# K, Q and values of a tile in one row, and one refill for both

**Profiler page.** How to read it: one execution, slowest core, us unless ns; L and a number is a source line. 1 busy time by engine, 2 the same in 40 slices (tenths; PEclk the granted TensorE clock), 3 DMA queues, 4 the chain that set the end, 5 groups by cost and what they waited for, 6 DMA issues and landing times.

```text
span 1015.2 us, 16470 instructions
## 1 busy us (share of the span) xinstructions
PE 986.2 (97%) x5906; PEld 801.3 (79%) x5907; DVE 396.2 (39%) x692; ACT 325.8 (32%) x554; POOL 177.1 (17%) x125
## 2 busy tenths in 40 slices
PE   8999979999999999999999999999999999999996
PEld 7888637888888888877888888888888888888885
DVE  6587561222222222224443444434344443434332
ACT  3444421222222222223343333333333333333331
POOL 4032129200371900046000100100010000001001
PEclk9999989999999999999999999999999999999999
DMA  8899684311133521212010101100110100001001
GB/s 307 300 324 365 235 219 129 125 45 47 38 129 122 165 83 41 83 62 94 1 42 1 42 1 42 42 1 5 38 41 0 41 10 31 0 0 42 1 1 41
DMA packets 30286, 84.73 MB, mean 83 GB/s; under 512 B 4512, under 2 KB 4512, under 8 KB 30240
## 3 DMA queue, kind: packets, MB, share of 16 engines
q1 hardware_dynamic: 17488, 47.83, 14.0%
q0 software_dynamic: 8192, 29.39, 8.9%
q10 hardware_dynamic: 4560, 6.88, 1.8%
HBM read 62.54 MB, written 21.54 MB: 83 GB/s over the span
## 4 chain that ended last, share of the span: by engine, by line
PE 91%; DMA 3%; DVE 2%; issue 1%; POOL 1%; ACT 1%; SPq 0%; POOLq 0%; DVEq 0%; ACTq 0%
PE duo L822 9%; PE duo L821 9%; PE duo L823 9%; PE solo L708 4%; PE duo L692 4%; PE duo L693 4%; PE solo L710 4%; PE duo L694 4%; PE solo L709 4%; PE solo L829 4%; PE solo L831 4%; PE solo L830 4%; PE duo L829 4%; PE duo L831 4%; PE duo L830 4%; PE duo L701 2%
## 5 line engine op out<-in xcount | busy, mean ns | idle before, releaser
L821 PE MATMUL duo<-mem_r,W 128*128 128x512 f32 x384 | 153.6, 400 | 0.1
L822 PE MATMUL duo<-mem_r,W 128*128 128x512 f32 x384 | 151.9, 396 | 0.0
L823 PE MATMUL duo<-mem_r,W 128*128 128x512 f32 x384 | 151.2, 394 | 0.0
L1007 ACT ACTIVATE mem<-mem 128x512 f32<-128x512 f32 x96 | 60.7, 632 | 268.1 <-DVE mem L1336 268.1
L1339 DVE SCALAR_TENSOR_TENSOR mem<-duo,mem 128x512 f32<-128x512 f32 x96 | 66.3, 691 | 130.7 <-ACT mem L1009 130.7
L541 POOL DMA_INDIRECT out<-staging,mem x24 | 23.2, 966 | 510.6 <-DVE staging L1327 507.3
L1336 DVE TENSOR_SCALAR mem<-duo 128x512 f32<-128x512 f32 x96 | 66.3, 691 | 112.8 <-PE duo L823 112.1
L1341 DVE TENSOR_TENSOR mem_r<-mem,mem_r 128x512 fp32r<-128x512 f32 x96 | 69.6, 725 | 66.9 <-ACT mem_r L1011 66.9
L821 PEld LDWEIGHTS duo<-mem_r,W 128*128 128x128 f32 x384 | 72.5, 189 | 16.9 <-issue 0.7
L823 PEld LDWEIGHTS duo<-mem_r,W 128*128 128x128 f32 x384 | 72.1, 188 | 17.2
L822 PEld LDWEIGHTS duo<-mem_r,W 128*128 128x128 f32 x384 | 72.6, 189 | 15.4
(11 more groups left out here) (201 smaller groups left out, 1523.5 us busy)
## 6 DMA issues: line engine op xcount, KB each, us to landing
W_plain<-in_qk SPq DMA_DIRECT2D x48, 312.0 KB, 5.8
W_plain<-in_v SPq DMA_DIRECT2D x48, 260.0 KB, 5.3
staging<-in_moe_w POOLq DMA_DIRECT2D x8, 1024.0 KB, 6.8
mem<-xs SPq DMA_DIRECT2D x27, 257.0 KB, 2.7
ys<-mem ACTq DMA_DIRECT2D x26, 256.5 KB, 3.8
mem<-ys SPq DMA_DIRECT2D x6, 1026.0 KB, 5.3
staging<-in_moe_w_in POOLq DMA_DIRECT2D x4, 1024.0 KB, 6.9
staging<-in_moe_w_out POOLq DMA_DIRECT2D x4, 1024.0 KB, 5.7
```

What stands on the lines that cost most here:

```text
L821: nc.tensor.matmul(psA[f % 2], w_in_at(0, kk, f), gxh[j][:, kk, :], start=(kk == 0), stop=False)
L822: nc.tensor.matmul(psA[f % 2], w_in_at(0, kk, f), gxl[j][:, kk, :], start=False, stop=False)
L823: done = nc.tensor.matmul(psA[f % 2], w_in_at(1, kk, f), gxh[j][:, kk, :], start=False, stop=(kk == KD - 1))
```

**Old kernel.**

| | before |
|---|---|
| time, median of 3 | 1017.7 us (1015.7 to 1018.5) |
| profiled execution, its time and its span | 1016.76 us, 1015.2 us |
| TensorE matmuls busy | 986.2 us (97%) |
| VectorE, ScalarE, GpSimd busy | 39%, 32%, 17% |
| K/Q loads | 48, 312 KB each, 5.8 us from issue to landing (median) |
| value loads | 48, 260 KB each, 5.3 us |
| chain of waits by engine | PE 91%, DMA 3%, DVE 2% |
| scores of the first and the last tile (first matmul) | 6.5 us, 102.4 us |

**Computes.**

```python
for c in range(seq // 32):                      # attention, per head
    k_full = concat([mem_k, k[c*32-16 : c*32+40]])      # 8 + up to 56 keys
    v_full = concat([mem_v, v[c*32-16 : c*32+40]])
    a = softmax(q[c*32 : c*32+32] @ k_full.T / sqrt(64))
    out[c*32 : c*32+32] = a @ v_full
...
logits = x @ w_gate + modality_bias[modality_id]
e = argmax(logits); gate_w = softmax(logits)[e]
x = gate_w * (relu(x @ w1[e]) @ w2[e])          # 512 -> 1024 -> 512
...
out = elu(x @ w_in) @ w_out                     # 512 -> 2048 -> 512
```

**Modification.** The host lays V, K, Q of even heads and Q, K, V of odd heads behind each other in one row of 9,152 bytes (`SIDE` = 2,288 floats), and the areas of a buffer are arranged in the same order, so that each half of a tile is one transfer of 64 rows. Tile 0 is still loaded by four transfers. Tiles 1 to 3 wait for both kinds of zeros, tiles from 4 on for the outputs of tile g-4. The scores wait for the whole tile; the outputs no longer wait for a load (but for tile 0). The host's arrays carry the same numbers.

```diff
@@ -74,6 +74,8 @@
 V_COLS = CPT * PAIRS * (HD + 1)
 K_PITCH = K_COLS + Q_COLS
 QK_COLS = 2 * K_COLS + Q_COLS
+V_PITCH = V_COLS + QK_COLS
+SIDE = V_COLS + K_COLS + Q_COLS
 
 
 class Chain:
...
@@ -160,9 +162,10 @@
 
         in_cols = QK_COLS + 2 * V_COLS
         assert NBUF * in_cols <= RANK
-        qk_in = [W_plain[:, in_cols * j:in_cols * j + QK_COLS] for j in range(NBUF)]
-        keys_in = [W_plain[:, in_cols * j:in_cols * j + 2 * K_PITCH].rearrange("p (h c) -> p h c", h=2) for j in range(NBUF)]
-        v_win = [W_plain[:, in_cols * j + QK_COLS:in_cols * (j + 1)].rearrange("p (h c) -> p h c", h=2) for j in range(NBUF)]
+        tile_in = [W_plain[:, in_cols * j:in_cols * (j + 1)] for j in range(NBUF)]
+        qk_in = [buffer[:, V_COLS:V_COLS + QK_COLS] for buffer in tile_in]
+        keys_in = [buffer[:, V_COLS:V_COLS + 2 * K_PITCH].rearrange("p (h c) -> p h c", h=2) for buffer in tile_in]
+        v_win = [bass.AP(buffer.tensor, buffer.offset, ((RANK, P), (V_PITCH, 2), (1, V_COLS))) for buffer in tile_in]
 
 
         fixed = Area(mem, 0, MEM_COLS)
...
@@ -344,24 +347,22 @@
 
         @block.sync
         def _(sp):
-            for g in range(N_TILES):
+            for h in range(2):
+                sp.wait_ge(side_zero[h], 1)
+                sp.dma_start(qk_in[0][h:P:2, K_COLS * h:K_COLS * h + K_PITCH],
+                             qkv[0, HD * h:HD * h + HD, V_COLS * (1 - h):V_COLS * (1 - h) + K_PITCH]).then_inc(loaded[0], 16)
+            for h in range(2):
+                sp.wait_ge(value_zero[h], 1)
+                sp.dma_start(v_win[0][h:P:2, h, :], qkv[0, HD * h:HD * h + HD, K_PITCH * h:K_PITCH * h + V_COLS]).then_inc(first_values, 16)
+            for g in range(1, N_TILES):
                 j = g % NBUF
-                if g >= NBUF:
-                    sp.wait_ge(scored, g - NBUF + 1)
-                for h in range(2):
-                    if g == 0:
-                        sp.wait_ge(side_zero[h], 1)
-                    elif g < NBUF and h == 0:
-                        sp.wait_ge(keys_zero[j], 2)
-                    sp.dma_start(qk_in[j][h:P:2, K_COLS * h:K_COLS * h + K_PITCH], qk[g, HD * h:HD * h + HD]).then_inc(qk_loaded[j], 16)
-                if g >= NBUF:
+                if g < NBUF:
+                    sp.wait_ge(keys_zero[j], 2)
+                    sp.wait_ge(values_zero[j], 2)
+                else:
                     sp.wait_ge(summed, g - NBUF + 1)
                 for h in range(2):
-                    if g == 0:
-                        sp.wait_ge(value_zero[h], 1)
-                    elif g < NBUF and h == 0:
-                        sp.wait_ge(values_zero[j], 2)
-                    sp.dma_start(v_win[j][h:P:2, h, :], v[g, HD * h:HD * h + HD]).then_inc(v_loaded[j], 16)
+                    sp.dma_start(tile_in[j][h:P:2, (V_COLS + K_COLS) * h:(V_COLS + K_COLS) * h + SIDE], qkv[g, HD * h:HD * h + HD]).then_inc(loaded[j], 16)
 
 
             sp.wait_ge(first_known, 2)
...
@@ -568,7 +569,7 @@
             def score(g):
 
                 j, use = g % NBUF, g // NBUF
-                pe.wait_ge(qk_loaded[j], 32 * (use + 1))
+                pe.wait_ge(loaded[j], 32 * (use + 1))
                 if g >= 2:
                     pe.wait_ge(shifted_ready, g - 1)
                 for r in range(PAIRS):
...
@@ -609,8 +610,8 @@
 
             def outputs(g):
 
-                j, use = g % NBUF, g // NBUF
-                pe.wait_ge(v_loaded[j], 32 * (use + 1))
+                if g == 0:
+                    pe.wait_ge(first_values, 32)
                 if g >= 1:
                     pe.wait_ge(x_ready, g)
                 pe.wait_ge(probsT_ready, g + 1)
...
@@ -1384,13 +1385,13 @@
         at = [P * t + CHUNK * c for c in range(CPT + 1)]
         k_w.append(np.concatenate([x for n in at[:CPT] for x in (k_pad[:, :, n:n + CHUNK], mem_k)] + [k_pad[:, :, at[CPT]:at[CPT] + HALO]], axis=2))
     k_w = np.stack(k_w, axis=2).reshape(BATCH, PAIRS, 2, TPB, K_ROW, HD).transpose(0, 3, 2, 5, 1, 4).reshape(N_TILES, 2, HD, K_COLS)
-    qk = np.stack([np.concatenate([k_w[:, 0], q_t[:, 0]], axis=2), np.concatenate([q_t[:, 1], k_w[:, 1]], axis=2)], axis=1)
     v_w = np.stack([np.concatenate([v_pad[:, :, CHUNK * n:CHUNK * n + CHUNK], mem_v, v_pad[:, :, CHUNK * n + CHUNK:CHUNK * n + WIN]], axis=2) for n in range(n_chunks)], axis=2)
     v_w = np.pad(v_w, ((0, 0), (0, 0), (0, 0), (0, 0), (0, 1)), constant_values=1.0)
-    v_w = v_w.reshape(BATCH, PAIRS, 2, TPB, CPT, KEYS, HD + 1).transpose(0, 3, 2, 5, 4, 1, 6).reshape(N_TILES, P, V_COLS)
+    v_w = v_w.reshape(BATCH, PAIRS, 2, TPB, CPT, KEYS, HD + 1).transpose(0, 3, 2, 5, 4, 1, 6).reshape(N_TILES, 2, HD, V_COLS)
+    qkv = np.stack([np.concatenate([v_w[:, 0], k_w[:, 0], q_t[:, 0]], axis=2), np.concatenate([q_t[:, 1], k_w[:, 1], v_w[:, 1]], axis=2)], axis=1)
     modality = modality.reshape(N_TILES, P).T
     modality_bias = np.broadcast_to(modality_bias[None], (P, N_MOD, E))
-    return {"qk": qk.reshape(N_TILES, P, Q_COLS + K_COLS), "v": v_w, "moe_modality_id": modality, "moe_modality_bias": modality_bias}
+    return {"qkv": qkv.reshape(N_TILES, P, SIDE), "moe_modality_id": modality, "moe_modality_bias": modality_bias}
 
 
 def kernel(**inputs):
```

More of the change, by code:

```diff
@@ L144, in program @@
 def program(nc, args, out, dram, mem, mem_r, W_plain, W, staging):
-    qk, v, modality, w_gate, modality_bias, w1, w2, w_in, w_out = args
+    qkv, modality, w_gate, modality_bias, w1, w2, w_in, w_out = args
     xs, ys = dram["xs"], dram["ys"]
@@ L262, in program @@
         psR = [duo[1][:, 0, :], duo[1][:, 1, :], solo[0][:, :], solo[2][:, :]]
-        qk_loaded = [sem(f"qk_loaded{j}") for j in range(NBUF)]
-        v_loaded = [sem(f"v_loaded{j}") for j in range(NBUF)]
+        loaded = [sem(f"loaded{j}") for j in range(NBUF)]
+        first_values = sem("first_values")
         keys_zero = [sem(f"keys_zero{j}") for j in range(NBUF)]
@@ L1357, in build @@
 def build(nc, args, out):
-    (qk, v, modality, w_gate, modality_bias, w1, w2, w_in, w_out) = args
+    (qkv, modality, w_gate, modality_bias, w1, w2, w_in, w_out) = args
     dram = {
@@ L1370, in build @@
         program(nc, args, out, dram, mem, mem_r, parts[0], W, staging)
-_INS = ["qk", "v", "moe_modality_id", "moe_w_gate", "moe_modality_bias", "moe_w1", "moe_w2", "moe2_w_in", "moe2_w_out"]
+_INS = ["qkv", "moe_modality_id", "moe_w_gate", "moe_modality_bias", "moe_w1", "moe_w2", "moe2_w_in", "moe2_w_out"]
 def _laid_out(np, q, k, v, mem_k, mem_v, modality, modality_bias):
```

**Outcome.** Slower: a run takes 0.60% more time than it did.

| | before | after |
|---|---|---|
| time, median of 6 runs each | 1017.05 us (1015.7 to 1018.59) | 1022.24 us (1020.31 to 1025.55) |
| ratio, 95% interval | | 1.0060 (1.0041 to 1.0080) |
| profiled execution, its time and its span | 1016.76 us, 1015.2 us | 1021.23 us, 1019.3 us |
| scores of tile 1 start | 11.46 us | 12.85 us |
| outputs of tile 13 start | 66.23 us | 67.44 us |

The changed kernel is slower by some 0.5%: the medians lie 5.2 us apart, and the ratio, with its interval, is 1.0060 (the quotient of these two medians is 1.0051). The profiled executions place the loss: the last tile of attention is 4.8 us later, and from there on the two traces differ by less than 1 us in length (906.2 us before, 905.6 us after, from those outputs to the end of the span).

What follows compares the result with a forecast made beforehand. TensorE (3.73 us per tile) and the input loads were taken to run at almost the same pace in attention, with DMA engines full beside scatters. 1017.7 + 1 (start) + 2.8 (waits beside scatters) = 1021.5 us, range 1016.5 to 1028.

Steps and rivals of the forecast that it cites:

- Both terms of the sum: Attention: 1 us lost at the start plus 2.8 us for waits beside the scatters, added to 1017.7 us.
- The start: Scores of tile 1, begun at 11.53 us before, must wait for zeroed values and 0.53 MB more: 1 us later.
- The stretch with scatters beside the loads: Attention with full DMA engines: a backlog of 3 to 4 us, absorbed by the old lead; 2 to 3 us become waits.
- The price of a load in the quiet stretch: Attention without scatters: about 2 us plus 3.3 us for 1.17 MB at 350 GB/s, fitting the 7.5 us lead.
- the loss did reach the end: After attention: everything hangs on its last tile, so a loss in attention goes to the end one for one.
- It takes away lead: K and Q of tile g: Attention loads: K and Q issued two tile times before their scores (7.5 us) instead of three (11.2 us).
- The change removes half of the load issues, which limited nothing: Attention loads: half of the issues go, which limited nothing; rows become 9.2 KB long.
- The other side: Attention loads: longer rows make full DMA engines a few per cent faster, removing present input waits; about 1016 us.

Runs made afterwards that it cites:

- The late request alone: Kernel before, four transfers per tile; only K/Q loads of tile g wait for the outputs of g-4 instead of its scores: 1018.3 us beside 1017.59, ratio 1.0003.

**Why the prediction was right, and where it was not.**

**Main cause.** In the changed kernel the scores of a tile need all of its 1.17 MB, and all of it is asked for only two tile times ahead. The waits of TensorE for loads rose from 1.6 to 8.8 us. With these two waits alone put into the kernel before, four transfers as ever, it took 1.0106 of its time, more than the 1.0060 of the change. The late request alone took 1.0003 and the scores' wait for the values alone 1.0028.

**The forecast was slower by 3.8 us, to 1021.5 us; the medians lie 5.2 us apart, at 1022.24 us.** Both terms of the sum were real, and both came out larger than forecast.

**The start, forecast at 1 us.** The scores of tile 1 came 1.4 us later (12.85 us against 11.46), since they need the values too: with both waits but four transfers, K and Q asked for as early as before, they still came at 12.61 us. With tiles 1 to 3 loaded by four transfers, and their scores waiting for K and Q alone, they came at 10.77 us. What was left out is the clock: after 3.00 us of idleness TensorE's granted clock was 0.57 from 14 to 18 us, near half, and the outputs of tile 1 were 2.3 us late. In the profiled executions only 0.7 us of this was left by tile 4. That is luck of these two traces: the kernel before had meanwhile stood still for 1.6 us inside two groups of matmuls, where it waited for no load, and the changed kernel had no such stop.

**The stretch with scatters beside the loads, forecast at 2 to 3 us.** Between the outputs of tiles 13 and 23 the changed kernel lost 3.6 us (46.31 us against 42.75). That lead decides this was right: with a fifth buffer, that is three tile times of lead, the same tiles took 42.96 us and the waits for loads there were gone. The price of a load in the quiet stretch, 2 us and then 3.3 us for the bytes, fits too: of the changed kernel's loads of half a tile from 30 to 46 us the median took 5.5 us from issue to landing, the longest 6.5, within the 7.5 us of lead, and TensorE was busy for 16.00 of 16 us in both kernels. And the loss did reach the end: the last outputs of attention were 4.8 us late, the span 4.1 us longer.

**The step that was incomplete: "It takes away lead: K and Q of tile g".** The prediction counted all 1.17 MB of a tile but laid the loss of this stretch to K and Q being asked for later. That alone cost nothing measurable (1018.3 us beside 1017.59), and 1.4 us between tiles 13 and 23 in its trace. That the scores need the values too, which the prediction named only for the start, cost more: alone 1021.4 us beside 1017.59, and 3.1 us between these tiles. The values had been asked for only two tile times before the scores already; before the outputs, where they were waited for until now, that was nearly four.

**"The change removes half of the load issues, which limited nothing".** Nothing shows that merging costs. By the ratios it gives back some 5 us (1.0106 with the two waits and four transfers, 1.0060 with the two of the change), from five and six executions. By the traces it is about 1 us, once the stops where the program waits for nothing are taken off, and the waits for loads are the same. So this step stands neither refuted nor confirmed.

**The other side, longer rows making the DMA engines faster.** It did not come about: the load queue took 14.2% of the engines' time after, 14.0% before, for the same bytes.

**What stays open.** With five buffers and the first tiles loaded by four transfers, the changed kernel still took 1.0032 (1.0007 to 1.0058) of the kernel before, with no waits for loads after 50 us that the profile names. In its trace the last outputs of attention came 1.85 us late, and TensorE had stood still for 3.98 us inside groups of matmuls, against 2.18 us in the kernel before; without these stops the two end attention together (an estimate: 106.85 us against 106.80). Whether such stops also make the 0.32% of the other executions, one trace can't say. With five buffers alone the kernel took 1022.23 us beside 1017.59, no better than the change, though the one execution that was profiled, its fastest, shows the waits gone. That extra lead saves time in the typical execution is therefore not shown.

**What to carry to other kernels.**

When two transfers become one, ask for each consumer how long before its use the last byte is requested, not the first: the merged one takes the latest request and the earliest use of its parts. Two waits that each cost little may cost more together once they use up the same slack (1.0003 and 1.0028 alone, 1.0106 together), so test them together and not only one by one. Slack that a quiet stretch doesn't need may be all that carries a busy one, and time lost before a stretch that a full engine paces was not regained there in these traces. Before two single traces are compared, take off the stops at which the program waits for nothing: here they came to 0 to 4 us of 110, as much as half of the effect and more.

**What the runs showed of the hardware that I had not expected.**

TensorE stops now and then in the middle of a group of independent matmuls, for 0.2 to 2.0 us, with no releaser: three times in the kernel before (0.55, 1.03 and 0.60 us), never in the changed one, four times with five buffers and the first tiles loaded by four transfers (0.27, 1.31, 0.43 and 1.97 us). In eight traces, of the kernels before and after and of six variants, there are 17 such stops up to the end of attention, and they lie at only eight places of the program: after the 13th matmul of the scores of tile 3 in three traces, after the 9th of the outputs of tile 3 in three, after the 20th of the scores of tile 23 in two, and so on. A place has a long stop in one trace and none in the next. Packets of instructions are moved beside the loads, one of 16 KB every 6 to 7 us on average. Together this speaks for TensorE waiting for its own code behind the loads; no run shows it.

The same 16 matmuls that keep TensorE busy before the scores of tile 1 took 3.20 us in the profiled execution before and 2.05 us in the one after. So 1.15 us of the 3.00 us that the scores of tile 1 then waited had been hidden before by slower matmuls, not by anything in the change. A third trace bears this out: in the kernel before with only its later K/Q loads asked for later, these matmuls took 2.05 us too, and the scores of tile 1 came at 10.45 us in place of 11.46.
